# TensorE's attention program written as a loop over chunks, with its groups reordered and the state carry on ScalarE

### What is the reference?

```python
# r, k, v: (4, 8, 768, 48); w, u: (8, 48)
state = np.zeros((B, H, D, D), dtype=np.float32)
for t in range(S):
    kt, vt, rt = (k[:, :, t], v[:, :, t], r[:, :, t])
    cur = np.einsum('bhd,bhe->bhde', u[None] * kt, vt)
    y[:, :, t] = np.einsum('bhd,bhde->bhe', rt, state + cur)
    state = w[None, :, :, None] * state + np.einsum('bhd,bhe->bhde', kt, vt)
...
x = y.transpose(0, 2, 1, 3).reshape(B * S, H * D)     # (3072, 384)
skip_score = x @ w_skip
logits = x[skip_score > 0] @ w_gate                   # 8 experts
```

### What does the change do?

TensorE's attention program becomes a loop over the 6 chunks of a sequence, whose body holds the 4 sequences. Its waits compare semaphores with values computed from the loop's register, and groups have an increment of an otherwise unused semaphore behind their waits. Several semaphores start one ahead, so that the first pass waits as the others do; state, x_out, xb and PSUM are zeroed where the first pass reads them. The groups of a chunk stand in another order, by the shape in which the array is tiled. The gate's matmuls take all 128 positions at once. The state carried to the next chunk is written by ScalarE in four scaled copies, in place, where VectorE wrote it in one multiply into one of two buffers.

```diff
-        RKS, KVS, WS, DECS, XS = 3, 4, 3, 3, 3
+        RKS, KVS, WS, DECS, XS, XBS = 3, 4, 3, 4, 4, 2
...
+            for s in (att_ready, k_row_ready, sum_ready, x_ready, xb_ready):
+                sp.sem_inc(s, LEAD)
+            sp.sem_inc(state_ready, B * LEAD)
...
-            def carried(j):
-                b, c = ORDER[j]
-                dve.wait_ge(sum_ready, j + 1)
-                nc.vector.tensor_tensor(state[:, b, (c + 1) % 2].rearrange("p (q e) -> p q e", q=PAIRS),
-                                        state_sum[:].rearrange("p (q e) -> p q e", q=PAIRS),
-                                        times(POW + 1, 2 * D), ALU.mult).then_inc(state_ready, 1)
...
+            for b in range(B):
+                nc.vector.memset(state[:, b], 0.0).then_inc(zeroed, 1)
...
+            def carried(j):
+                b, c = ORDER[j]
+                act.wait_ge(sum_ready, j + 1 + LEAD)
+                act.wait_ge(half_ready, j + 1)
+                act.wait_ge(state_read, j + 1)
+                for q in range(PAIRS):
+                    cols = slice(q * 2 * D, (q + 1) * 2 * D)
+                    ins = nc.scalar.activation(state[:, b, cols], state_sum[:, j % 2, cols], ACT.Copy,
+                                               scale=w_pow[:, POW + 1, q:q + 1])
+                ins.then_inc(state_ready, 1)
...
-            key_rows(0)
-            turned_out(-1)
+            act.wait_ge(decay_ready, 1)
             for j in range(NT):
+                key_rows(j)
                 if j >= 1:
                     store(j - 1)
                 turned_out(j)
-                if j + 1 < NT:
-                    key_rows(j + 1)
+                if j >= 1 and ORDER[j - 1][1] + 1 < NC:
+                    carried(j - 1)
                 high(j)
...
-            def key_values(j):
-                pe.wait_ge(k_row_ready, j + 1)
-                pe.wait_ge(kv_loaded[j % KVS], kv_load_done(j))
-                if j >= 1:
-                    pe.wait_ge(sum_ready if ORDER[j - 1][1] + 1 < NC else half_ready, j)
+            def key_values(c, b):
+                pe.wait_ge(k_row_ready, at(c, b) + 1 + LEAD)
+                pe.wait_ge(kv_loaded[b], c * 16 + 16)
+                pe.wait_ge(sum_ready, at(c, b) + LEAD)
+                pe.sem_inc(pe_go, 1)
...
-                for n in range(KT):
-                    for a in range(2):
-                        mm = nc.tensor.matmul(ps_gate[a * HALF:(a + 1) * HALF, (i + 1) * G:(i + 2) * G],
-                                              xb[:, (j + 2) % XS, n * P + a * HALF:n * P + (a + 1) * HALF],
-                                              gate_w[:, n, :], start=(n == 0), stop=(n == KT - 1))
+                    mm = nc.tensor.matmul(ps_gate[:, bass.ds((row_before + 1) * G, G)], xb[:, (b - 1) % XBS, n * P:(n + 1) * P],
+                                          gate_w[:, n, :], start=(n == 0), stop=(n == KT - 1))
...
-            for j in range(NT):
-                scores(j)
-                key_values(j)
-                turn_and_bonus(j)
-                from_state(j)
-                if j + 1 < NT:
-                    turn_keys(j + 1)
-                if j >= 1:
-                    gate(j - 1)
-                from_chunk(j)
-            turn_and_bonus(NT)
-            gate(LAST)
+            bonus(0, 0)
+            with pe.Fori(0, NC) as c:
+                for b in range(B):
+                    scores(c, b)
+                    turn_keys(c, b)
+                    turn_before(c, b)
+                    gate(c, b)
+                    key_values(c, b)
+                    from_chunk(c, b)
+                    bonus(c, b + 1)
+                    from_state(c, b)
+            turn_before(NC, 0)
+            gate(NC, 0)
+            pe.wait_ge(xb_ready, NT + 1 + LEAD)
+            gate(NC, 1)
```

More of the change, by code:

```diff
@@ L101, in build @@
         LAST = NT - 1
+        LEAD = 1
         w_col = sb("w_col", [P, PAIRS])
@@ L120, in build @@
         att = sb("att", [P, 2, 2, PAIRS, HALF])
-        state = sb("state", [P, B, 2, DM])
+        state = sb("state", [P, B, DM])
         half_state = sb("half_state", [P, 2, DM])
-        state_sum = sb("state_sum", [P, DM])
+        state_sum = sb("state_sum", [P, 2, DM])
         v_bonus = sb("v_bonus", [P, 2, DM])
-        xb = sb("xb", [P, XS, DM + H])
+        xb = sb("xb", [P, XBS, DM + H])
         x_out = sb("x_out", [P, XS, DM])
@@ L143, in build @@
         u_ready = sem("u_ready")
-        kv_zeroed = sem("kv_zeroed")
+        decay_ready = sem("decay_ready")
+        zeroed = sem("zeroed")
+        pe_go = sem("pe_go")
         safe_step = sem("safe_step")
@@ L158, in build @@
         state_ready = sem("state_ready")
+        state_read = sem("state_read")
         y_done = sem("y_done")
@@ L162, in build @@
         turned = sem("turned")
+        bonus_done = sem("bonus_done")
         xb_ready = sem("xb_ready")
@@ L211, in load_kv @@
                     sp.wait_ge(v_bonus_ready, j - KVS + 1)
-                    sp.wait_ge(y_done, 2 * (j - KVS + 1))
+                    sp.wait_ge(y_done, j - KVS + 1)
                 sp.dma_start(v_in[:, n], v_rows[row(j)]).then_inc(kv_loaded[n], 16)
@@ L257, in product @@
                 if j >= 2:
-                    pool.wait_ge(turned, j - 1)
+                    pool.wait_ge(bonus_done, j - 1)
                 nc.gpsimd.tensor_tensor(prod[:, j % 2], rk_in[:, n, 0], rk_in[:, n, 1], ALU.mult).then_inc(prod_ready, 1)
             def bonus_rows(j):
-                pool.wait_ge(xb_ready, j + 1)
+                pool.wait_ge(xb_ready, j + 1 + LEAD)
                 pool.wait_ge(kv_loaded[j % KVS], kv_load_done(j))
                 if j >= 2:
-                    pool.wait_ge(x_ready, j - 1)
+                    pool.wait_ge(x_ready, j - 1 + LEAD)
                 nc.gpsimd.tensor_tensor(v_bonus[:, j % 2].rearrange("p (h d) -> p h d", h=H),
                                         v_in[:, j % KVS].rearrange("p (h d) -> p h d", h=H),
-                                        xb[:, j % XS, DM:DM + H].unsqueeze(2).to_broadcast([P, H, D]),
+                                        xb[:, j % XBS, DM:DM + H].unsqueeze(2).to_broadcast([P, H, D]),
                                         ALU.mult).then_inc(v_bonus_ready, 1)
@@ L283, in _ @@
                     low_out(j - 1)
+            pool.sem_inc(prod_ready, 1)
             low_out(LAST)
@@ L306, in _ @@
             for a in range(2):
-                nc.vector.memset(ps_kv[:, a, 0:DM], 0.0).then_inc(kv_zeroed, 1)
+                nc.vector.memset(ps_kv[:, a, 0:DM], 0.0).then_inc(zeroed, 1)
+            nc.vector.memset(x_out[:, XS - 1], 0.0).then_inc(zeroed, 1)
+            nc.vector.memset(xb[:, XBS - 1], 0.0).then_inc(zeroed, 1)
             dve.wait_ge(w_col_loaded, 16)
@@ L331, in result @@
             def result(j):
-                dve.wait_ge(y_done, 2 * (j + 1))
+                dve.wait_ge(y_done, j + 1)
                 dve.wait_ge(v_bonus_ready, j + 1)
@@ L335, in result @@
                     dve.wait_ge(x_stored[j % XS], store_done(j - XS))
-                    dve.wait_ge(turned, j - XS + 3)
+                    dve.wait_ge(turned, j - XS + 2)
                 nc.vector.tensor_tensor(x_out[:, j % XS], ps_y[:, 0:DM], v_bonus[:, j % 2],
@@ L348, in half_way @@
                 dve.wait_ge(kv_done, 4 * (j + 1))
[L349 to L354, removed]
+                dve.wait_ge(state_ready, j + 1)
+                nc.vector.tensor_tensor(half_state[:, j % 2], ps_kv[:, 0, 0:DM], state[:, b],
+                                        ALU.add).then_inc(half_ready, 1)
             def summed(j):
                 dve.wait_ge(half_ready, j + 1)
-                if j >= 1:
-                    dve.wait_ge(state_ready, j)
-                nc.vector.tensor_tensor(state_sum[:], ps_kv[:, 1, 0:DM], half_state[:, j % 2], ALU.add).then_inc(sum_ready, 1)
-            def carried(j):
-                b, c = ORDER[j]
-                dve.wait_ge(sum_ready, j + 1)
-                nc.vector.tensor_tensor(state[:, b, (c + 1) % 2].rearrange("p (q e) -> p q e", q=PAIRS),
-                                        state_sum[:].rearrange("p (q e) -> p q e", q=PAIRS),
-                                        times(POW + 1, 2 * D), ALU.mult).then_inc(state_ready, 1)
+                if j >= 2:
+                    dve.wait_ge(state_ready, min(j - 1, NT - B) + B * LEAD)
+                nc.vector.tensor_tensor(state_sum[:, j % 2], ps_kv[:, 1, 0:DM], half_state[:, j % 2], ALU.add).then_inc(sum_ready, 1)
             def low_in(j):
@@ L386, in _ @@
             after(tile_decay)
+            dve.sem_inc(decay_ready, 1)
+            dve.wait_ge(zeroed, 8)
             dve.wait_ge(mask_ready, 2)
@@ L394, in _ @@
                     decayed(j + 2)
-                if ORDER[j][1] + 1 < NC:
-                    summed(j)
+                summed(j)
                 if j >= 1:
                     low_in(j - 1)
-                if ORDER[j][1] + 1 < NC:
```

(118 more changed lines are left out.)

### What did one profiled run look like?

The page is one execution under the profiler, slowest core; times in us unless marked ns, Lnnn a source line. Parts: engine busy times, 40 slices in busy tenths (PEclk is TensorE's granted clock), DMA queues, the critical chain, the costliest instruction groups (busy, mean ns, idle before and its releaser), DMA issues.

```text
span 788.6 us, 16125 instructions
## 1 busy us (share of the span) xinstructions
PE 709.3 (90%) x6650; PEld 645.5 (82%) x6650; DVE 538.6 (68%) x571; ACT 393.3 (50%) x443; POOL 120.1 (15%) x128
## 2 busy tenths in 40 slices
PE   5898998914999999929799999999999999999997
PEld 5787887803999999927789888898998889899886
DVE  7989598675666766622687776567777766677776
ACT  1222132201455555504686656676666657666670
POOL 5556365312122222210000000000000000000000
PEclk9889599955999999969899999999999999999999
DMA  8657466205666566711010001011001101000101
GB/s 232 160 153 196 144 171 177 80 12 189 200 238 234 196 199 234 239 66 40 1 41 0 17 25 40 0 40 40 0 0 40 40 0 40 0 1 1 42 0 41
DMA packets 35862, 70.31 MB, mean 89 GB/s; under 512 B 3850, under 2 KB 25372, under 8 KB 35810
## 3 DMA queue, kind: packets, MB, share of 16 engines
q1 hardware_dynamic: 29760, 58.60, 24.1%
q0 software_dynamic: 2304, 6.23, 2.2%
q10 hardware_dynamic: 3746, 4.74, 1.8%
HBM read 57.82 MB, written 12.58 MB: 89 GB/s over the span
## 4 chain that ended last, share of the span: by engine, by line
PE 48%; DVE 4%; ACT 2%; issue 1%; ACTq 0%; DVEq 0%
PE ps_h L1331 8%; PE ps_h L1333 8%; PE ps_h L1332 8%; PE ps_res L1347 8%; PE ps_res L1348 8%; PE ps_res L1349 8%; PE ps_h L1322 1%; ACT h L1405 1%; DVE n L1459 1%; DVE n L1457 1%; DVE g_lo L1463 1%; ACT e L1409 0%; DVE g_hi L1461 0%; DVE e L1470 0%; DVE n L1474 0%
## 5 line engine op out<-in xcount | busy, mean ns | idle before, releaser
L1347 PE MATMUL ps_res<-wout_hi,g_hi 128*128 128x384 f32 x352 | 120.9, 344 | 4.2 <-DVE g_lo L1449 4.2
L1405 ACT ACTIVATE h<-ps_h 128x512 f32<-128x512 f32 x96 | 56.6, 598 | 129.4 <-PE ps_h L1333 107.9
L1348 PE MATMUL ps_res<-wout_lo,g_hi 128*128 128x384 f32 x352 | 120.3, 342 | 0.0
L1349 PE MATMUL ps_res<-wout_hi,g_lo 128*128 128x384 f32 x352 | 120.2, 342 | 0.0
L1331 PE MATMUL ps_h<-x_hi,win_hi 128*128 128x512 f32 x288 | 114.2, 397 | 1.9 <-DVE x_lo L1435 1.4
L1332 PE MATMUL ps_h<-x_lo,win_hi 128*128 128x512 f32 x288 | 114.2, 397 | 0.0
L1333 PE MATMUL ps_h<-x_hi,win_lo 128*128 128x512 f32 x288 | 114.2, 396 | 0.0
L1470 DVE TENSOR_SCALAR e<-h 128x2048 f32<-128x2048 f32 x24 | 29.5, 1227 | 85.3 <-ACT h L1405 85.3
L1474 DVE SCALAR_TENSOR_TENSOR n<-e 128x2048 f32<-128x2048 f32 x24 | 55.0, 2293 | 45.6 <-ACT e L1409 45.6
L1347 PEld LDWEIGHTS ps_res<-wout_hi,g_hi 128*128 128x128 f32 x352 | 67.0, 190 | 5.3 <-DVE g_lo L1449 4.6
L1348 PEld LDWEIGHTS ps_res<-wout_lo,g_hi 128*128 128x128 f32 x352 | 67.0, 190 | 0.7
(11 more groups left out here) (178 smaller groups left out, 1555.0 us busy)
## 6 DMA issues: line engine op xcount, KB each, us to landing
w_in<-in_moe_w SPq DMA_DIRECT2D x18, 1536.0 KB, 6.8
rk_in<-in_rk_cols SPq DMA_DIRECT2D x42, 192.0 KB, 4.0
w_stage<-in_ffn_pieces SPq DMA_DIRECT2D x24, 256.0 KB, 3.0
v_in<-in_v_rows SPq DMA_DIRECT2D x24, 192.0 KB, 4.1
x_rows<-x_out ACTq DMA_DIRECT2D x24, 192.0 KB, 3.8
x<-x_rows SPq DMA_DIRECT2D x6, 768.0 KB, 4.5
out_rows<-res SPq DMA_DIRECT2D x24, 192.0 KB, 1.9
rk_in<-in_rk_cols SPq DMA_DIRECT2D x3, 512.0 KB, 5.4
```

The source lines that it names most:

```text
L1347: nc.tensor.matmul(dst, g_hi[:, q % 2, f, toks], wout_hi[:, at, :], start=lead, stop=False)
L1348: nc.tensor.matmul(dst, g_hi[:, q % 2, f, toks], wout_lo[:, at, :], start=False, stop=False)
L1349: mm = nc.tensor.matmul(dst, g_lo[:, q % 2, f, toks], wout_hi[:, at, :], start=False, stop=end)
L1405: nc.scalar.activation(h2[:, q % 2, f, :], ps_h2[f][:], ACT.Copy).then_inc(h2_ready[f], 1)
```

### What were the times without the change?

| | |
|---|---|
| time, median of 3 runs | 787.76 us (786.55 to 795.3) |
| the profiled execution's own time | 790.37 us |
| its span | 788.6 us |
| PE busy, share of the span | 709.3 us, 90% |
| PEld busy | 645.5 us, 82% |
| DVE busy | 538.6 us, 68% |
| ACT busy | 393.3 us, 50% |
| POOL busy | 120.1 us, 15% |

### What did the forecast say?

The prediction took TensorE to set the pace in the attention part, slowed by issue gaps and the low clock after them. Its terms summed to -13 + 6.5, about -6.5 us, giving 781 us, range 767 to 800.

### Faster or slower?

Run time went up by 0.64%.

The changed kernel takes 792.72 us (median of 19 runs, 787.77 to 805.02), the kernel before 790.15 us in the same series (19 runs, 782.14 to 800.37). The ratio is 1.0064, 95% interval 1.0035 to 1.0094: 0.6% slower. The profiled execution of the changed kernel took 797.38 us, with a span of 795.6 us.

What follows compares the result with a forecast made beforehand.

Steps and rivals of the forecast that it cites:

- the one on VectorE: Attention part: VectorE loses 1.5 us a chunk, 30.1 us in all, to ScalarE, so 3 us of x_out waits go.
- The pace of a chunk: Attention part: TensorE sets the pace, one chunk of 147 matmul instructions taking 5.7 us at clock 1.00.
- The gaps and the clock: TensorE's attention program: a loop with fewer new instructions wins 8 us of issue gaps and low clock.
- The price of register waits and branches: TensorE's loop: some thirteen register waits and five semaphore increments a chunk cost 0.2 us each chunk, 5 us in all.
- The strongest way to the other side: TensorE's loop: branches and register waits stall matmuls 0.8 us a chunk, gaps lower the clock; 800 us; slower 0.25.
- The gate and the tiling: TensorE's chunk: half the gate's matmuls and one tiling change a chunk go, an estimated 2 us won.
- The start: Start of the attention part: waiting for more memsets costs 1 us, chunk 0's full state products 0.5 us.

### Why was the prediction wrong?

**The main cause.** The forecast was 781 us, faster; it came out 0.6% slower. The step that failed was the one on VectorE: that it loses 1.5 us a chunk to ScalarE, was near TensorE's pace, and so 3 us of waits for x_out (the chunk's result, which TensorE turns) go. The waits for x_out grew instead, from 3.7 to 11.9 us, and each chunk at the upper clock took 5.70 us, where undisturbed ones had taken 5.02 to 5.30 us.

Two things were missed. The first is the size of what left VectorE. The carry's own work was 0.60 us; the other 1.0 us of its 1.62 us was spent beside GpSimd's product. The second is the new order of groups, whose effect on the other engines stood at nothing in the sum. In it the turned result stands ahead of key-values. That starts GpSimd's product (r times k, for the bonus) 0.30 us before VectorE's dec (the decay of r and k), where dec used to go first, and dec went from 1.21 to 2.06 us. It also closes a ring: key-values stands behind the turned result, which waits for x_out, which comes after dec in VectorE's order, which comes after half_state (the state in the middle of the chunk), which waits for key-values. It was the order and not the carry's leaving that put the product beside dec: with the carry alone put back on VectorE dec still took 1.94 us at the median, and with key-values alone moved ahead of the turned result, the carry staying on ScalarE, it took 1.21 us.

With GpSimd's product alone made to wait until VectorE's win_lo (a piece of the weights' split, after dec) was done, and nothing else altered, dec took 1.21 us, the chunk 4.83 us with TensorE never idle from 60 to 140 us, and the kernel was faster than the one before: 784.18 us, ratio 0.983 (0.974 to 0.991). The changed kernel had 18 chunks at the upper clock; times 0.87 us they make 15.7 us, more than the whole predicted gain of 6.5 us.

The Trainium skill, page "SBUF — State Buffer", section "Who interferes with whom", says that a VectorE instruction with two SBUF inputs contends with a GpSimd instruction that reads SBUF, and that "Issue order, not op shape, decides who blocks." The traces agree on both sides: dec behind the product, 2.06 us for 1.21 us; and, in a variant with key-values ahead of the turned result, GpSimd's v_bonus behind dec, 1.41 us for 0.83 us.

**The pace of a chunk: misread.** The prediction took 5.7 us as the length of a chunk at the upper clock, from 512 matmul instructions between 140 and 160 us. That stretch holds the end of the attention part. The two chunks that begin and end in it took 4.83 us each, the one ahead of them 5.60 us. VectorE was not only near the pace: in the kernel before's chunk of 5.18 us from 55.87 us on it was never idle.

**The gaps and the clock (8 us won): right for the gaps, open for the clock.** The "issue" gaps, 9.0 us, went to nothing in one traced execution and to 0.2 us in a second, and the clock was 1.00 from 60 to 160 us. But part of the lower clock only moved to the start: the kernel before had four chunks of 8.36 to 9.92 us, the changed one five of 8.69 us in one trace and three of 8.69 to 10.53 us in the other. With the loop alone written out again, gaps of 5.4 us and a clock of 0.53 between 140 and 160 us came back, and the median was 12 us higher than with the loop, 805.14 for 792.72 us. The two medians are from different series, and the ratios to the kernel before, 1.010 (0.998 to 1.023) and 1.006 (1.0035 to 1.0094), overlap; so the traces show the gain, and the whole times leave its size open. It offsets part of what the collision costs.

**The price of register waits and branches (5 us): not there.** A chunk took 5.70 us with the loop and 5.68 to 5.72 us without it; and with the product moved, 4.83 us in the loop is as short as the two shortest chunks of the kernel before. The strongest way to the other side was thus named wrongly: slower it was, but not by the branches.

**The gate and the tiling (2 us won): the gate went the other way.** Half the matmuls with twice the positions are not half the time: at the upper clock the six instructions take 0.73 us where the twelve took 0.52 us. In all, nothing was won: TensorE's own chunk is 4.83 us in the new order, with the product moved, and was 4.83 us in the two shortest chunks of the kernel before. The order by tiling does matter to TensorE: with key-values moved in between the scores and the turned result a chunk took 5.22 to 5.33 us with TensorE idle 0.29 us in 20 us, some 0.4 us more. What each change of tiling costs was not measured by itself.

**The start: no term in the sum.** The scores began 0.73 us later in one trace of the changed kernel and 1.42 us later in the other, about the 1 us forecast for the memsets. But the five chunks at 8.69 us, 3 us each over 5.70 us, were not in it. The kernel before lost about as much in other places: it too had chunks of 8.36 to 9.92 us up to 96 us. The changed kernel once more showed two chunks of 8.69, one of 5.62 and one of 10.53 us at its start; and with 24 matmuls, whose result nothing reads, put ahead of the first group the speed was up at once, fell again at 20 us behind an idle time of 2.9 us marked issue, and the time was 790.83 us. So this stretch varies between executions, and the kernel before pays about the same elsewhere; what sets its length stays open.

**The carry on ScalarE was a gain in the new order.** With the carry alone put back on VectorE a chunk at the upper clock took 6.34 to 6.36 us, 0.65 us more and not 1.5 us; the clock kept falling, and the kernel took 820.07 us.

### What carries over to other kernels?

Before counting an instruction's mean duration as work that can be moved away, compare its shortest with its median and look at what runs beside it: the difference may be a wait on another engine, which can turn up again at another instruction. When groups are reordered, follow the ring of waits through all engines with the durations as they will then be, since a new order can put another engine's whole chain between two of TensorE's groups, as here, where it won TensorE itself nothing; and look at which instructions of two other engines it brings side by side. Where a long written-out program shows idle time marked "issue", a loop can remove most of it at no cost per pass that these traces show; in four of six traces of looped kernels one gap of 0.2 to 2.9 us was left, before 36 us. In the variant with the loop written out, the low clock behind the gaps cost more than the gaps.

### What did the runs show of the hardware?

Waits on register values and a loop's branches cost TensorE nothing measurable, in a program of 141 matmul instructions in 4.83 us: a chunk took 5.70 us with them and 5.68 to 5.72 us without.

The written-out program moved 0.64 MB through the instruction queue and had 9.0 us of idle time marked issue; the looped one moved 0.26 MB and had none in the same stage. With the loop alone written out again it was 0.62 MB and 5.4 us.

Idle time of 0.66 us in each chunk of 5.70 us left the clock at 1.00 for 100 us; a chunk of 6.35 us with the carry on VectorE, where x_out kept TensorE waiting up to 1.3 us, saw it fall again and again.

The recorded clock and the durations can disagree at the start. From 20 to 60 us the changed kernel's rows say 1.00, but its group of 32 matmuls into ps_y takes 1.92 us where it takes 1.11 us later, and the chunk 8.69 us. These are the durations of the lower level, 1.2 GHz for 2.4 GHz: in the variant with the product moved, the same group takes 1.92 us and the chunk 8.69 us between 40 and 60 us, where the recorded clock is 0.50.

```profile
40.00:60.00 20.00, 20.00 (x366) 19.01 (x364) 8.70 (x14) 7.62 (x24) 9.21 (x8) 1.00 0.49 124
...
50.64 1.92 PE L543 MATMUL ps_y<-v_in,att 64*64 64x48 f32 x32
...
58.62 1.11 PE L543 MATMUL ps_y<-v_in,att 64*64 64x48 f32 x32
```

The Trainium skill, page "TensorE: Matmul & The Clock Gate", section "Seeing it yourself", warns that the clock's recorded events have been observed to be unreliable; these rows are a case of it, and the time of one group is the better witness.
